# The second gating in groups of two tiles, and 20 instead of 12 zero products behind the second counts

## The chip, the cores and the metric

One core of a Trainium2 chip runs the whole program: pooled attention, a top-2 mixture of experts, a top-1 mixture of experts. The metric is the device time of one execution in microseconds (us), the median of three runs.

## The reference

The change touches the routing of the second mixture: the logits of all 4608 tokens, the expert of each and the numbers that follow from them.

```python
def _moe2_ref(x, w_gate, w_output_gate, w1, w2):      # x: 4608 x 512, gates: 512 x 8, 8 experts
    logits = x @ w_gate
    e_idx = np.argmax(logits, axis=1)
    logits_s = logits - logits.max(-1, keepdims=True)
    probs = np.exp(logits_s)
    probs /= probs.sum(-1, keepdims=True) + 1e-09
    gate_w = probs[np.arange(N), e_idx]
    eom = 1.0 / (1.0 + np.exp(-(x @ w_output_gate)))
    ...                                                # per expert: relu(x @ w1) @ w2
        out[mask] = gate_w[mask, None] * eom[mask, e, None] * ye
```

## The kernel before

The first mixture leaves its result x2 in HBM. The second gating reads x2 back in 36 tiles of 128 tokens: ScalarE issues one transfer per tile into one of six slots; TensorE transposes the tile in four pieces into PSUM (psX and psQ in turn), ScalarE copies it to SBUF, TensorE multiplies it by the two gates (16 columns) into psO, and VectorE copies the logits out. TensorE runs one tile ahead with the transposes, and products of zeros (`fill`, bf16, 512 columns) stand among them; a burst of 46 stands ahead. Behind the gating come the choice of the expert on VectorE, the counts on TensorE, 12 zero products (`keep_warm`), and nine batches that spread the tokens over the tiles of the experts: VectorE, ScalarE and GpSimd make one-hot tiles and TensorE adds up their products (L1174). The tables and the 43 tiles of the second mixture's experts follow. No other work of TensorE lies beside this chain, while GpSimd and the weight queue load and split the next expert's weights.

Of the kernel before, what the change touches and what calls it, by code (L numbers as in the profile page):

```python
# [15 lines left out]
PRIMED = 1  # L16
# [5 lines left out]
DM = H * D  # L22
# [3 lines left out]
E, F = 8, 1024  # L26
P = 128
HP = P // 2
NT = NTOK // P
# [11 lines left out]
M1, M2 = T1 + T1 % 2, T2 + T2 % 2  # L41
OB = 4
KC, FC = DM // P, F // P
# [4 lines left out]
FAR = 3.0e38  # L48
SCORE_SCALE = 1.0 / (POOL * 8.0)
XB = 3  # L50
X2B = 6
BURST = 46
IDLE1, IDLE2 = 12, 12
STIR = 24
WARM_UP = 44
CONSTS = 9
# [6 lines left out]
def moe_kernel(nc, q, k, v, w_gate, w_noise, noise, w1a, w2a, w_gate2, w_out2, w1b, w2b, out):  # L63
    x1 = nc.dram_tensor("x1", (NTOK, DM), F32, kind="Internal").ap()
    pooled_v = nc.dram_tensor("pooled_v", (B, H, SP, D), F32, kind="Internal").ap()
    x2 = nc.dram_tensor("x2", (NTOK + DUMMY, DM), F32, kind="Internal").ap()

    with ExitStack() as ctx:
        def sb(name, shape, dt=F32):
            return ctx.enter_context(nc.sbuf_tensor(name, shape, dt))  # L70

        def sem(name):
            return ctx.enter_context(nc.semaphore(name))
# [3 lines left out]
        ident = sb("ident", [P, P])  # L77
# [12 lines left out]
        gates = sb("gates", [P, 2, KC, 2 * E])  # L90
# [3 lines left out]
        lg = sb("lg", [P, 2 * E, NA])  # L94
# [16 lines left out]
        start = (nc.sbuf_base + 63) // 64 * 64  # L111
        slot_bytes = 2 * CH * 512 * 4

        def area(at):
            place = [at]

            def put(name, shape, dt=F32):
                n = 4
                for s in shape[1:]:
                    n *= s  # L120
                t = nc.alloc_sbuf_tensor_at(name, shape, dt, offset=place[0])
                place[0] += (n + 31) // 32 * 32
                assert place[0] <= nc.sbuf_usable_end, name
                return t
            return put

        put = area(start)
        x2t = put("x2t", [P, X2B, DM])
        put = area(start)
        oh_lo = put("oh_lo", [P, 2, OB, P])  # L130
        oh_eq = put("oh_eq", [P, 2, OB, M1])
        oh_hi = put("oh_hi", [P, 2, OB, 2, M1])
        assert 4 * OB * 2 * (P + 3 * M1) <= X2B * DM * 4
        start += X2B * DM * 4
        put = area(start)
        W = put("W", [P, 2 * 2 * CH, 512], F32R)
        xg = put("xg", [P, 2, DM])
# [4 lines left out]
        hl = put("hl", [P, F], F32R)  # L142
        y = put("y", [P, 2, DM])
        put = area(start + 2 * slot_bytes)
        x2T = put("x2T", [P, 2, DM])
        rt = put("rt", [P, 8, E * NA])
        chosen = put("chosen", [P, E, CW])
        totals = put("totals", [P, E // 2, P])
        put = area(start)
        ring = put("ring", [P, RINGS, CUT, POOL * D])  # L150
        put = area(start + slot_bytes)
# [18 lines left out]
        def ps(name, n):  # L170
            return ctx.enter_context(nc.psum_tensor(name, [P, n, 512], F32))

        psS, psT, psO, psQ, psX = ps("psS", 2), ps("psT", 2), ps("psO", 2), ps("psQ", 1), ps("psX", 1)
# [5 lines left out]
        gates2_loaded = sem("gates2_loaded")  # L179
# [82 lines left out]

        x2_loaded = [sem(f"x2_loaded{i}") for i in range(X2B)]
        g_t_done = sem("g_t_done")
        g_T_ready = sem("g_T_ready")
        g_lg_done = sem("g_lg_done")
        g_copied = sem("g_copied")
# [17 lines left out]
        def xa_use(i):  # L285

            return 5 * (i // J) + i % J // 2
# [280 lines left out]
        def _(act):  # L568
# [38 lines left out]
            for i in range(-4, NA):  # L607
# [29 lines left out]
                if tile(i) and xa_full(i):  # L637
                    act.wait_ge(xa_ready, i + 1 + PRIMED)
                    n, m = xa_use(i) % XB, step // 2 * 2
# [69 lines left out]
            experts(0, T1)  # L709


            def load_x2(i, slot):
                act.dma_start(x2t[:, slot, :], x2[bass.ds(i * P, P)]).then_inc(x2_loaded[slot], 16)

            def copy_x2T(i, par):
                act.wait_ge(g_t_done, i + 1 + PRIMED)
                act.wait_ge(g_lg_done, i - 1 + 2 * PRIMED)
                act.copy(x2T[:, par, :], (psX, psQ)[par][:, 0, :]).then_inc(g_T_ready, 1)

            for par in range(2):  # L720
                act.wait_ge(y_stored[par], 16 * ((T1 + 1 - par) // 2) + 16)
            for i in range(X2B):
                load_x2(i, i)
            with act.Fori(0, NT // X2B - 1) as it:
                for r in range(X2B):
                    copy_x2T(X2B * it + r, r % 2)
                    load_x2(X2B * it + r + X2B, r)
            for i in range(NT - X2B, NT):
                copy_x2T(i, i % 2)

            totals_out(1)
            act.wait_ge(r_abs, 2)
# [11 lines left out]
        def _(dve):  # L744
# [23 lines left out]
            for i in range(-4, NA):  # L768
                if tile(i):
# [17 lines left out]
                    n = xa_use(i)  # L787
# [9 lines left out]
                    c = i - half  # L797
# [38 lines left out]
            def link(ins):  # L836

                links[0] += 1
                ins.then_inc(chain, 1)
                dve.wait_ge(chain, links[0])  # L840
# [8 lines left out]
            def choose(np_, nt, logits, onehot, peak, tmp):  # L849

                k3 = key[0:np_].unsqueeze(2).broadcast_to([np_, E, nt])
                link(dve.tensor_reduce(peak, logits.rearrange("p e i -> p i e"), AX, ALU.max))
                tt(tmp, logits, peak.unsqueeze(1).broadcast_to([np_, E, nt]), ALU.is_equal)
                tt(tmp, tmp, k3, ALU.mult)
                link(dve.tensor_reduce(col[0:np_, 11, 0:nt], tmp.rearrange("p e i -> p i e"), AX, ALU.max))
                tt(onehot, tmp, col[0:np_, 11, 0:nt].unsqueeze(1).broadcast_to([np_, E, nt]), ALU.is_equal)
# [94 lines left out]
            def f96(i):  # L951
                return rt[:, i].rearrange("p (e i) -> p e i", e=E)
# [41 lines left out]
            experts(0, T1)  # L994


            with dve.Fori(0, NT // 2) as it:
                for r in range(2):
                    dve.wait_ge(g_lg_done, 2 * it + r + 1 + 2 * PRIMED)
                    dve.tensor_copy(lg[:, :, bass.ds(2 * it + r, 1)], psO[:, r, 0:2 * E].unsqueeze(2)  # L1000
                                    ).then_inc(g_copied, 1)

            l2, o2 = lg[:, 0:E, 0:NT], lg[:, E:2 * E, 0:NT]
            picked = chosen[:, :, 0:NT]
            link(dve.memset(chosen[:, :, NT:CW], 0.0))
            dve.wait_ge(g_copied, NT + PRIMED)
            choose(P, NT, l2, picked, col[:, 0, 0:NT], f96(3))
            dve.sem_inc(r_chosen, 1)
            dve.tensor_tensor(f96(0), l2, col[:, 0, 0:NT].unsqueeze(1).broadcast_to([P, E, NT]),
# [24 lines left out]
        def _(pe):  # L1034
            for s in (kt_done, vt_done, vw_done, qt_done, s_done, pt_done, pv_done, xT_done, l1_done, hT_done,
                      l2_done, g_t_done, g_lg_done):
                pe.sem_inc(s, PRIMED)
            pe.sem_inc(g_lg_done, PRIMED)
            pe.wait_ge(consts_dve, 3)

            def keep_warm(count, bank):
# [37 lines left out]
            for i in range(-4, NA):  # L1079
# [12 lines left out]
                if tile(i + 3):  # L1092
# [5 lines left out]
                    for n, u, hd in sorted(units(i + 3), key=lambda unit: unit[0] % 4):  # L1098
                        a, c = divmod(n, 4)
                        low, high = sides[a]  # L1100
                        for e, (top, end) in enumerate(sides):
# [3 lines left out]
                                          start=True, stop=True)  # L1105
# [29 lines left out]
                if tile(i + 1):  # L1135
# [7 lines left out]
                    for n, u, hd in units(i + 1):  # L1143
                        for e, (top, end) in enumerate(sides):
                            t = pe.matmul(psO[top:end, u // 4, u % 4 * OW:(u % 4 + 1) * OW],  # L1145
                                          pT[:, u * P + top:u * P + end], vp[:, (2 * pair + e) % 4, hd, :],
                                          start=True, stop=True)
# [106 lines left out]
            def fill(bank, count):  # L1254
                for _ in range(count):
                    pe.matmul(bank, zeros_r[:, 0:P], zeros_r[:, 0:512], start=True, stop=True)

            def transpose_x2(i, load, slot, par, warm):
                pe.wait_ge(x2_loaded[slot], 16 * load + 16)
                pe.wait_ge(g_T_ready, i - 1 + PRIMED)  # L1260
                fill((psX, psQ)[par][:, 0, :], warm)
                for c in range(KC):
                    last = pe.transpose((psX, psQ)[par][:, 0, c * P:(c + 1) * P],
                                        x2t[:, slot, c * P:(c + 1) * P], ident[:])
                last.then_inc(g_t_done, 1)

            def gate(i, par, warm):
                pe.wait_ge(g_T_ready, i + 1 + PRIMED)
                pe.wait_ge(g_copied, i + PRIMED)
                fill(psO[:, par, :], warm)  # L1270
                for c in range(KC):
                    for lo in (0, HP):
                        last = pe.matmul(psO[lo:lo + HP, par, 0:2 * E], x2T[:, par, c * P + lo:c * P + lo + HP],  # L1273
                                         gates[:, 1, c, :], start=(c == 0), stop=(c == KC - 1))
                last.then_inc(g_lg_done, 1)

            pe.wait_ge(gates2_loaded, 32)
            pe.wait_ge(y_ready, T1 + PRIMED)
            fill(psX[:, 0, :], BURST)
            pe.wait_ge(x2_loaded[0], 16)  # L1280
            for c in range(KC):
                last = pe.transpose(psX[:, 0, c * P:(c + 1) * P], x2t[:, 0, c * P:(c + 1) * P], ident[:])
            last.then_inc(g_t_done, 1)
            for r in range(X2B):
                transpose_x2(r + 1, (r + 1) // X2B, (r + 1) % X2B, (r + 1) % 2, 2)
                gate(r, r % 2, 1)
            with pe.Fori(1, NT // X2B - 1) as it:
                for r in range(X2B):
                    transpose_x2(X2B * it + r + 1, it + (r + 1) // X2B, (r + 1) % X2B, (r + 1) % 2, 1)
                    gate(X2B * it + r, r % 2, 0)  # L1290
            for i in range(NT - X2B, NT):
                if i + 1 < NT:
                    transpose_x2(i + 1, (i + 1) // X2B, (i + 1) % X2B, (i + 1) % 2, 1)
                gate(i, i % 2, 0)

            counts(1)
            keep_warm(IDLE2, psT[:, 0, :])
# [32 lines left out]
```

## Time and profile before

| what | before |
|---|---|
| time, median of 3 runs (lowest, highest) | 1912.39 us (1912.3, 1915.65) |
| the profiled execution's own time | 1918.84 us |
| its span in the profile | 1917.1 us |
| PE busy over the span | 1835.8 us (96%) |
| burst of 46 zero products starts | at 1266.38 us |
| first transposes of the second gating | at 1276.30 us |
| last gate product's group starts | at 1327.62 us |
| fillers in the gating beside the burst | 47 |
| DMA busy share, 1276 to 1287 us and 1287 to 1300 us | 0.95 and 0.92 |
| ScalarE's copy of one transposed tile, 128x512 | 0.59 us |
| in one batch of the spread: DVE oh_eq and oh_lo, ACT oh_hi x4, POOL oh_hi | 0.62 and 0.69, 1.00, 0.92 us |
| products of experts in tile 1 of the second mixture start | at 1367.07 us |

Times inside the profile are counted from the start of the span. PE is TensorE's matmuls, PEld its weight loads, DVE VectorE, ACT ScalarE, POOL GpSimd. The granted clock (PEclk) is a share of full speed: 1.00 is 2.4 GHz, 0.50 is 1.2 GHz.

### The profile page before, as it was taken

What the parts mean: (1) busy time and instruction counts of PE and PEld (TensorE: products, weight loads), DVE (VectorE), ACT (ScalarE), POOL (GpSimd) and SP (SyncE); (2) the same over time, 40 slices, a digit from 0 to 9 for tenths busy, and PEclk for the clock granted to TensorE, in tenths of its full rate; (3) what the DMA queues carried; (4) which work ended last, traced back from release to release, by engine and by line L of the source; (5) the groups of instructions that cost most, each with busy time, mean ns of one, the idle gap of its engine ahead of it and who ended that gap; (6) DMA issues with size and microseconds to landing.
All of it is one profiled execution on the core that took longest, in us unless ns stands there. A gap on an engine that the chain in (4) does not pass through costs nothing.

```text
span 1917.1 us, 40875 instructions
## 1 busy us (share of the span) xinstructions
PE 1835.8 (96%) x11631; PEld 1495.7 (78%) x11632; DVE 546.3 (28%) x1196; ACT 498.0 (26%) x904; POOL 855.5 (45%) x842
## 2 busy tenths in 40 slices
PE   6999779999999999999999999999899999999997
PEld 4777567888888888888888888866788888788886
DVE  3565772222222222222222222212422222222221
ACT  2444342222222222222222222223222222122221
POOL 1457147264462633626427263151277637716210
PEclk8999989999999999999999999998799999999999
DMA  7886704243342432424325243154034323413100
GB/s 217 220 248 202 277 12 111 54 93 81 65 105 36 108 66 55 115 40 93 82 38 127 38 108 65 22 155 148 18 112 122 104 79 107 138 40 104 41 28 6
DMA packets 95721, 185.86 MB, mean 97 GB/s; under 512 B 23020, under 2 KB 25068, under 8 KB 95664
## 3 DMA queue, kind: packets, MB, share of 16 engines
q1 hardware_dynamic: 59760, 106.34, 18.6%
q0 software_dynamic: 24672, 58.75, 15.3%
q10 hardware_dynamic: 11232, 19.99, 3.2%
q8 instruction: 38, 0.62, 0.1%
q14 instruction: 19, 0.16, 0.0%
HBM read 138.23 MB, written 52.30 MB: 99 GB/s over the span
## 4 chain that ended last, share of the span: by engine, by line
PE 89%; DVE 3%; issue 2%; DMA 2%; POOL 1%; SPq 1%; ACT 1%; ACTq 0%; POOLq 0%; DVEq 0%
PE psQ L1204 12%; PE psQ L1206 12%; PE psS L1206 12%; PE psS L1205 12%; PE psS L1204 12%; PE psQ L1205 12%; PE psT L1233 5%; PE psX L1195 3%; PE psO L1145 2%; PE psT L1089 1%; PE psO L1273 1%; PE psS L1174 1%; PE psS L1103 1%; PE psT L1043 1%; PE psQ L1120 1%
## 5 line engine op out<-in xcount | busy, mean ns | idle before, releaser
L1204 PE MATMUL psQ<-W,hh 128*128 x976 | 393.3, 403 | 4.9 <-DVE hl L943 3.7
L1204 PE MATMUL psS<-W,xh 128*128 x976 | 391.8, 401 | 6.4 <-DVE xl L924 5.8
L1206 PE MATMUL psS<-W,xl 128*128 x976 | 383.9, 393 | 0.0
L1205 PE MATMUL psS<-W,xh 128*128 x976 | 383.2, 393 | 0.0
L1206 PE MATMUL psQ<-W,hl 128*128 x976 | 382.8, 392 | 0.0
L1205 PE MATMUL psQ<-W,hh 128*128 x976 | 380.9, 390 | 0.0
L522 POOL DMA_INDIRECT x<-y,scol x79 | 126.0, 1595 | 513.7 <-ACT y L687 256.9
L943 DVE TENSOR_TENSOR hl<-psT,hh 128x512 fp32r<-128x512 f32 x244 | 157.2, 686 | 629.0 <-ACT hh L701 629.0
L464 POOL TENSOR_TENSOR W<-raw,W 128x512 f32 x256 | 326.6, 1286 | 0.0
L687 ACT ACTIVATE y<-psQ,w_all 128x512 f32<-128x512 f32 x122 | 83.9, 688 | 618.1 <-PE psQ L1206 618.1
L1204 PEld LDWEIGHTS psS<-W,xh 128*128 128x128 f32 x976 | 184.6, 189 | 43.6 <-issue 7.9
L1206 PEld LDWEIGHTS psQ<-W,hl 128*128 128x128 f32 x976 | 183.5, 188 | 40.9
L1204 PEld LDWEIGHTS psQ<-W,hh 128*128 128x128 f32 x976 | 183.8, 188 | 40.2 <-issue 5.6
L1206 PEld LDWEIGHTS psS<-W,xl 128*128 128x128 f32 x976 | 184.0, 188 | 38.7
L1205 PEld LDWEIGHTS psS<-W,xh 128*128 128x128 f32 x976 | 184.6, 189 | 36.1
L1205 PEld LDWEIGHTS psQ<-W,hh 128*128 128x128 f32 x976 | 184.2, 189 | 35.6
L512 POOL DMA_INDIRECT xg<-x,gcol x122 | 127.3, 1043 | 83.6 <-issue 47.9
L468 POOL CAST W<-raw 128x512 f32 x256 | 154.1, 618 | 19.5 <-DMA raw<-in_moe_w_dram 13.0
L682 ACT CAST xh<-psX 128x512 fp32r<-128x512 f32 x122 | 71.7, 588 | 317.4 <-PE psX L1195 317.4
L527 POOL DMA_INDIRECT out_dram<-y,scol x43 | 44.0, 1023 | 236.7 <-ACT y L687 233.2
L928 DVE COPY scol<-idx_all 128x1 int32 (+1 forms) x122 | 18.7, 153 | 421.1 <-DMA x<-y,scol 324.1
L693 ACT ACTIVATE h<-psS 128x512 f32<-128x512 f32 x122 | 73.1, 599 | 241.3 <-PE psS L1206 241.3
(180 smaller groups left out, 1763.9 us busy)
## 6 DMA issues: line engine op xcount, KB each, us to landing
raw<-in_moe_w_dram SPq DMA_DIRECT2D x256, 256.0 KB, 2.7
ring<-in_k_dram SPq DMA_DIRECT2D x12, 768.0 KB, 6.9
ring<-in_v_dram SPq DMA_DIRECT2D x12, 768.0 KB, 12.2
x<-zeros SPq DMA_DIRECT2D x36, 256.0 KB, 2.9
x2t<-x ACTq DMA_DIRECT2D x36, 256.0 KB, 4.0
x<-xa ACTq DMA_DIRECT2D x16, 512.0 KB, 4.4
qb<-in_q_dram SPq DMA_DIRECT2D x6, 1024.0 KB, 19.0
xg<-x,gcol POOLq DMA_INDIRECT x122, 4.1
```

What stands on the lines that cost most here:

```text
L464: pool.tensor_tensor(lo, raw[:, j, :], high(j), ALU.subtract).then_inc(chunks_split, 1)
L468: pool.tensor_copy(high(j), raw[:, j, :]).then_inc(split_hi, 1)
L512: pool.indirect_dma_start(xg[:, par, :], None, table, ROWS(ap=gcol[:, par:par + 1], axis=0), bounds_check=bound_x, oob_is_err=False).then_ ...
L522: pool.indirect_dma_start(x2, ROWS(ap=scol[:, par:par + 1], axis=0), y[:, par, :], None, bounds_check=bound_y, oob_is_err=True, compute_op ...
L682: act.copy(xh[:], psX[:, 0, :]).then_inc(xh_ready, 1)
L687: act.activation(y[:, par, :], psQ[:, 0, :], ACT.Copy, scale=w_all[:, bass.ds(t, 1)]).then_inc(y_ready, 1)
L693: act.activation(h[:, 0:512], psS[:, 0, :], ACT.Relu).then_inc(relu_act, 1)
L943: dve.tensor_tensor(hl[:, c * 512:(c + 1) * 512], psT[:, c, :], hh[:, c * 512:(c + 1) * 512], ALU.subtract).then_inc(hl_ready, 1)
L1204: pe.matmul(o, a, hi, start=(c == 0), stop=False)
L1205: pe.matmul(o, a, lo, start=False, stop=False)
L1206: last = pe.matmul(o, b_, hi, start=False, stop=(c == count - 1))
L1233: last = pe.transpose(psT[:, c, f * P:(f + 1) * P], h[:, (4 * c + f) * P:(4 * c + f + 1) * P], ident[:])
```

## The change

Two tiles (a duo) share a transfer of 512 KB, a wait, eight transposes, one copy of 128x1024 and one copy of the logits; the transposes go to psT and psS, two banks each, and the logits of a duo to 32 columns of a psO bank. Three slots of two tiles take the place of six of one. All loops of the stage are written out. The fillers go by duo: three each before the transposes of duos 1 to 3, two each before those of duos 4 to 17, 37 in all where there were 47. IDLE2 goes from 12 to 20.

```diff
-X2B = 6
+X2B = 3
+DUOS = NT // 2
-IDLE1, IDLE2 = 12, 12
+IDLE1, IDLE2 = 12, 20
...
-            def load_x2(i, slot):
-                act.dma_start(x2t[:, slot, :], x2[bass.ds(i * P, P)]).then_inc(x2_loaded[slot], 16)
-
-            def copy_x2T(i, par):
-                act.wait_ge(g_t_done, i + 1 + PRIMED)
-                act.wait_ge(g_lg_done, i - 1 + 2 * PRIMED)
-                act.copy(x2T[:, par, :], (psX, psQ)[par][:, 0, :]).then_inc(g_T_ready, 1)
+            def load_x2(n):
+                act.dma_start(x2t[:, n % X2B], x2[2 * n * P:2 * (n + 1) * P].rearrange("(a p) n -> p a n", a=2)
+                              ).then_inc(x2_loaded[n % X2B], 16)
...
+            for n in range(X2B):
+                load_x2(n)
+            for n in range(DUOS):
+                act.wait_ge(g_t_done, n + 1 + PRIMED)
+                act.wait_ge(g_lg_done, max(n - 1, 0) + PRIMED)
+                act.copy(x2T[:, n % 2], (psT, psS)[n % 2][:, :, :]).then_inc(g_T_ready, 1)
+                if n + X2B < DUOS:
+                    load_x2(n + X2B)
...
+            for n in range(DUOS):
+                dve.wait_ge(g_lg_done, n + 1 + PRIMED)
+                dve.tensor_copy(lg[:, :, 2 * n:2 * n + 2], psO[:, n % 2, 0:4 * E].rearrange("p (a e) -> p e a", a=2)
+                                ).then_inc(g_copied, 1)
...
+            def transposes(n, warm):
+                pe.wait_ge(x2_loaded[n % X2B], 16 * (n // X2B + 1))
+                pe.wait_ge(g_T_ready, max(n - 1, 0) + PRIMED)
+                bank = (psT, psS)[n % 2]
+                fill(bank[:, 0, :], warm)
+                for a in range(2):
+                    for c in range(KC):
+                        last = pe.transpose(bank[:, a, c * P:(c + 1) * P], x2t[:, n % X2B, a, c * P:(c + 1) * P], ident[:])
                 last.then_inc(g_t_done, 1)
...
+            def gate(n):
+                pe.wait_ge(g_T_ready, n + 1 + PRIMED)
+                pe.wait_ge(g_copied, max(n - 1, 0) + PRIMED)
+                for a in range(2):
+                    for c in range(KC):
+                        for lo in (0, HP):
+                            last = pe.matmul(psO[lo:lo + HP, n % 2, a * 2 * E:(a + 1) * 2 * E],
+                                             x2T[:, n % 2, a, c * P + lo:c * P + lo + HP],
+                                             gates[:, 1, c, :], start=(c == 0), stop=(c == KC - 1))
                 last.then_inc(g_lg_done, 1)
...
+            fill(psT[:, 0, :], BURST)
+            transposes(0, 0)
+            for n in range(DUOS):
+                if n + 1 < DUOS:
+                    transposes(n + 1, 3 if n < 3 else 2)
+                gate(n)
 
             counts(1)
             keep_warm(IDLE2, psT[:, 0, :])
```

## Rows read from the trace of the kernel before

**Rows 1.** Timeline, second gating: start us, us, engine, operation [idle before <-releaser].
```profile
1277.76 0.60 PE L1256 MATMUL psQ<-zeros_r 128*128 128x512 bf16 x2 [0.86 <-DMA x2t<-x]
...
1301.15 0.65 PE L1273 MATMUL psO<-gates,x2T 128*64 128x16 f32 x16
...
1301.72 0.39 PE L1256 MATMUL psQ<-zeros_r 128*128 128x512 bf16 x1
...
1301.95 0.60 PE L1263 MATMUL psQ<-ident,x2t 128*128 128x128 f32 x4
...
1302.48 0.65 PE L1273 MATMUL psO<-gates,x2T 128*64 128x16 f32 x16
```

**Rows 2.** Timeline, the zero products behind the second counts, and the spread.
```profile
1336.09 5.05 PE L1043 MATMUL psT<-zeros_r 128*128 128x512 bf16 x12
...
1343.40 15.06 PE L1174 MATMUL psS<-oh_hi,oh_lo 128*128 128x88 f32 x72 [2.08 <-ACT oh_hi L658]
```

**Rows 3.** Windows of TensorE: stretch us, PE busy (instructions), PEclk, DMA share, GB/s.
```profile
1344.00:1345.00 1.00, 1.00 (x7) 0.57 0.00 0
```

More of the change, by code:

```diff
@@ L127, in moe_kernel @@
         put = area(start)
-        x2t = put("x2t", [P, X2B, DM])
+        x2t = put("x2t", [P, X2B, 2, DM])
         put = area(start)
@@ L132, in moe_kernel @@
         oh_hi = put("oh_hi", [P, 2, OB, 2, M1])
-        assert 4 * OB * 2 * (P + 3 * M1) <= X2B * DM * 4
-        start += X2B * DM * 4
+        assert 4 * OB * 2 * (P + 3 * M1) <= 2 * X2B * DM * 4
+        start += 2 * X2B * DM * 4
         put = area(start)
@@ L144, in moe_kernel @@
         put = area(start + 2 * slot_bytes)
-        x2T = put("x2T", [P, 2, DM])
+        x2T = put("x2T", [P, 2, 2, DM])
         rt = put("rt", [P, 8, E * NA])
@@ L709, in _ @@
             experts(0, T1)
-            def load_x2(i, slot):
-                act.dma_start(x2t[:, slot, :], x2[bass.ds(i * P, P)]).then_inc(x2_loaded[slot], 16)
-            def copy_x2T(i, par):
-                act.wait_ge(g_t_done, i + 1 + PRIMED)
-                act.wait_ge(g_lg_done, i - 1 + 2 * PRIMED)
-                act.copy(x2T[:, par, :], (psX, psQ)[par][:, 0, :]).then_inc(g_T_ready, 1)
+            def load_x2(n):
+                act.dma_start(x2t[:, n % X2B], x2[2 * n * P:2 * (n + 1) * P].rearrange("(a p) n -> p a n", a=2)
+                              ).then_inc(x2_loaded[n % X2B], 16)
             for par in range(2):
                 act.wait_ge(y_stored[par], 16 * ((T1 + 1 - par) // 2) + 16)
[L722 to L729, printed above, removed]
+            for n in range(X2B):
[6 more added lines that the diff above has]
+                    load_x2(n + X2B)
             totals_out(1)
@@ L994, in _ @@
             experts(0, T1)
[L997 to L1001, printed above, removed]
+            for n in range(DUOS):
+                dve.wait_ge(g_lg_done, n + 1 + PRIMED)
+                dve.tensor_copy(lg[:, :, 2 * n:2 * n + 2], psO[:, n % 2, 0:4 * E].rearrange("p (a e) -> p e a", a=2)
+                                ).then_inc(g_copied, 1)
             l2, o2 = lg[:, 0:E, 0:NT], lg[:, E:2 * E, 0:NT]
@@ L1005, in _ @@
             link(dve.memset(chosen[:, :, NT:CW], 0.0))
-            dve.wait_ge(g_copied, NT + PRIMED)
+            dve.wait_ge(g_copied, DUOS + PRIMED)
             choose(P, NT, l2, picked, col[:, 0, 0:NT], f96(3))
@@ L1037, in _ @@
                 pe.sem_inc(s, PRIMED)
-            pe.sem_inc(g_lg_done, PRIMED)
             pe.wait_ge(consts_dve, 3)
@@ L1256, in fill @@
                     pe.matmul(bank, zeros_r[:, 0:P], zeros_r[:, 0:512], start=True, stop=True)
[L1258 to L1264, printed above, removed]
-                last.then_inc(g_t_done, 1)
@@ L1267, in gate @@
[L1267 to L1274, printed above, removed]
+            def transposes(n, warm):
[6 more added lines that the diff above has]
+                        last = pe.transpose(bank[:, a, c * P:(c + 1) * P], x2t[:, n % X2B, a, c * P:(c + 1) * P], ident[:])
+                last.then_inc(g_t_done, 1)
@@ L1275, in gate @@
                 last.then_inc(g_lg_done, 1)
-            pe.wait_ge(gates2_loaded, 32)
             pe.wait_ge(y_ready, T1 + PRIMED)
[L1279 to L1294, printed above, removed]
+            fill(psT[:, 0, :], BURST)
+            transposes(0, 0)
```

## The prediction

> TensorE bounds the second gating: in the steady part one tile takes 1.33 us from gate group to gate group, 0.57 us of it the 16 gate products, 0.23 the filler, 0.53 the four transposes with what follows them [rows 1]. Transposes are 0.11 us apart, so about 0.1 of that 0.53 is a gap before the gate group. ScalarE's copy (0.59 us) and VectorE's are hidden.
>
> The change leaves products, transposes and bytes alone. A duo pays that gap once instead of twice: 2.55 us for 2.67, some 2 us over 18 duos. Ten fillers fewer give 2 us more. At the start TensorE waited until 1277.76 us for the second tile [rows 1]; the first duo needs both tiles before any transpose, and the next duo two more, which I put at 2 us lost against 1.5 us of fillers and work that hid there; with DMA 0.92 to 0.95 busy I add 0.5 us. The copy of 1024 columns, about 1.05 us, fits under a gate group and transposes. The stage should end about 3 us earlier.
>
> The zero products: 12 took 5.05 us, mostly at the half clock, and then TensorE idled 2.08 us before the spread [rows 2], in whose first microseconds the clock fell back to 0.57 and then 0.50 [rows 3]. Eight more run at the full clock, 0.22 us each, 1.7 us inside that idle time, so they delay nothing. If the clock then holds, a batch is bound by the one-hot tiles, about 1.36 us instead of 1.70, worth 2.7 us over nine batches; it may hold only for a part, so I count 1.8.
>
> Sum: 3.0 + 1.8 = 4.8 us less, 1907.6 us.
>
> The strongest way to the slower side: transfers of 512 KB with three slots come late while weights load, TensorE idles in each early duo, its clock falls to 0.50 and five duos run 2 us longer, about 1918 us.
>
> I give 1907.6 us, range 1904 to 1911.5; chances 0.66 faster by over 0.2%, 0.27 within 0.2%, 0.07 slower.

## The result and the profile after

| what | before | after |
|---|---|---|
| time, median (lowest to highest), 6 runs each | 1914.02 us (1911.64 to 1918.56) | 1906.24 us (1902.24 to 1912.17) |
| ratio to before, 95% interval | | 0.9962 [0.9946, 0.9978] |
| the profiled execution's own time | 1918.84 us | 1912.17 us |
| its span | 1917.1 us | 1910.5 us |
| ScalarE's last scaling of y in the first mixture starts | 1265.54 us | 1258.82 us |
| last copy of logits starts | 1328.42 us | 1321.87 us |
| first product of the spread starts | 1343.40 us | 1336.19 us |
| closing product of the spread starts | 1358.26 us | 1350.52 us |
| first expert product of the second mixture starts | 1367.07 us | 1359.33 us |

The kernel became faster by 0.38%. The two profiles alone don't show why. Their spans differ by 6.6 us, but the last scaling of y, which ends code that the change leaves alone, starts 6.72 us earlier already. From there to the first expert product, the stretch that holds the whole change (the stage, below), the two differ by 1.02 us only: 101.53 and 100.51 us. The profiled execution after is also the slowest of its six.

The timeline of the kernel after (start, duration, operation, idle time and its releaser) answers to [rows 1]. First its steady part:

```profile
1294.80 1.11 PE L1269 MATMUL psO<-gates,x2T 128*64 128x16 f32 x32
...
1295.84 0.60 PE L1251 MATMUL psT<-zeros_r 128*128 128x512 bf16 x2
...
1296.29 1.04 PE L1260 MATMUL psT<-ident,x2t 128*128 128x128 f32 x8
1297.25 1.11 PE L1269 MATMUL psO<-gates,x2T 128*64 128x16 f32 x32
...
1300.30 0.60 PE L1251 MATMUL psS<-zeros_r 128*128 128x512 bf16 x2 [1.94 <-DMA x2t<-x]
1300.75 1.73 PE L1260 MATMUL psS<-ident,x2t 128*128 128x128 f32 x8
1302.41 1.90 PE L1269 MATMUL psO<-gates,x2T 128*64 128x16 f32 x32
...
1306.91 1.48 PE L1269 MATMUL psO<-gates,x2T 128*64 128x16 f32 x32
...
1309.73 1.11 PE L1269 MATMUL psO<-gates,x2T 128*64 128x16 f32 x32
```

A duo takes 2.45 us from gate group to gate group (1294.80 to 1297.25); two tiles took 2.67 before. Then a transfer comes late, TensorE idles 1.94 us, and the next gate groups take 1.90 and 1.48 us where 1.11 is the rule. The windows (stretch, busy time and instructions of PE, PEld, DVE, ACT and POOL, then PEclk, DMA share, GB/s) say why:

```profile
1295.00:1300.00 5.00, 3.36 (x74) 2.88 (x70) 0.39 (x2) 1.93 (x2) 3.02 (x3) 1.00 1.00 286
1300.00:1305.00 5.00, 4.70 (x44) 3.73 (x45) 0.19 (x1) 1.01 (x1) 0.00 (x0) 0.59 0.73 248
1305.00:1310.00 5.00, 5.00 (x61) 4.21 (x59) 0.19 (x1) 1.18 (x2) 0.00 (x0) 0.72 0.51 146
```

The clock fell to half behind the idle time. The transposes of duos 4 to 17 start at 1281.19 to 1318.58 us, 13 steps in 37.39 us; at 2.455 us, the mean of undisturbed steps, they would take 31.9. So 5.5 us were lost to late transfers (1.94 us of idle time here and 0.30 for an earlier one) and to the clock behind one of them.

Behind the counts, the timeline of the kernel after answers to [rows 2]:

```profile
1328.90 4.48 PE L1038 MATMUL psT<-zeros_r 128*128 128x512 bf16 x20
...
1336.19 14.53 PE L1169 MATMUL psS<-oh_hi,oh_lo 128*128 128x88 f32 x72 [2.62 <-ACT oh_hi L659]
```

Twenty products took less time than the twelve did, since the clock had risen just before them (0.88 in the first window below), and TensorE idled 2.62 us, longer than before. The windows of TensorE, of which the last four answer to [rows 3]:

```profile
1328.00:1329.00 1.00, 1.00 (x10) 0.88 0.00 0
...
1336.00:1337.00 1.00, 0.81 (x7) 1.00 0.00 0
1337.00:1338.00 1.00, 0.96 (x9) 1.00 0.00 0
1338.00:1339.00 1.00, 0.92 (x7) 0.74 0.02 8
1339.00:1340.00 1.00, 1.00 (x6) 0.50 0.00 0
```

The clock fell in the spread as before, so the spread gained only 0.5 us. Neither half of the change shows its worth in this execution.

### The profile page after: what moved, and what is told of

Same layout as the page of the kernel before. It is cut to its first block, busy times and chain, and to the rows that moved or that the text cites. A ratio compares the mean times of both kernels' runs of the same rounds, so it can differ in the third digit from the quotient of the medians.

```text
span 1910.5 us, 40519 instructions
## 1 busy us (share of the span) xinstructions
PE 1832.1 (96%) x11629; PEld 1494.1 (78%) x11630; DVE 543.4 (28%) x1178; ACT 495.1 (26%) x886; POOL 855.6 (45%) x842
## 4 chain that ended last, share of the span: by engine, by line
PE 88%; DVE 3%; DMA 3%; issue 2%; SPq 1%; POOL 1%; ACT 1%; ACTq 0%; POOLq 0%; DVEq 0%
PE psQ L1199 12%; PE psQ L1201 12%; PE psS L1201 12%; PE psQ L1200 12%; PE psS L1200 12%; PE psS L1199 12%; PE psT L1228 5%; PE psX L1190 3%; PE psO L1140 2%; PE psT L1084 1%; DMA x2t<-x 1%; PE psS L1098 1%; PE psS L1169 1%; PE psT L1038 1%; PE psQ L1115 1%
## 5 line engine op out<-in xcount | busy, mean ns | idle before, releaser
L513 POOL DMA_INDIRECT xg<-x,gcol x122 | 127.3, 1044 | 83.9 <-issue 48.7
```

Of the source, the lines that this page charges most:

```text
L513: pool.indirect_dma_start(xg[:, par, :], None, table, ROWS(ap=gcol[:, par:par + 1], axis=0), bounds_check=bound_x, oob_is_err=False).then_ ...
```

## The experiments

Each profile is read by the stage, from ScalarE's last scaling of y to the first expert product, in four stretches. Times are us.

| kernel | gating, to the last copy of logits | to the first spread product | spread | to the first expert product | stage |
|---|---|---|---|---|---|
| before | 62.88 | 14.98 | 14.86 | 8.81 | 101.53 |
| after | 63.05 | 14.32 | 14.33 | 8.81 | 100.51 |
| the changed kernel once more | 62.38 | 14.44 | 15.43 | 8.81 | 101.06 |
| duos and fillers, 12 zero products | 63.62 | 14.97 | 15.42 | 8.82 | 102.83 |
| kernel before, 20 zero products | 63.83 | 15.00 | 10.23 | 8.56 | 97.62 |
| kernel before, 35 fillers | 61.25 | 15.00 | 15.42 | 8.82 | 100.49 |
| changed kernel, 32 zero products | 57.24 | 16.49 | 10.19 | 8.57 | 92.49 |
| changed kernel, four slots | 57.01 | 14.96 | 10.23 | 8.57 | 90.77 |

Every run also has its span and its mean granted clock. Their product is the clock that TensorE was granted, in us at full speed; span less that is what the half clock cost in granted time. The mean clock is recorded to 0.001, which is 1.9 us of such a span, so differences of about 2 us in these two columns are weak evidence. A mean clock of 0.977 or more is used as the sign of a spread at full speed: the three profiles that have one held the clock through the spread, the five with 0.975 or less lost it; in the runs without a trace this is inferred. The last two kernels were measured beside another set of the kernel before (9 runs, median 1914.17 us), and their ratios go by that one. The medians, each column by itself:

| kernel (runs) | time | span | granted | span less granted | runs with a mean clock of 0.977 or more |
|---|---|---|---|---|---|
| before (27) | 1913.59 | 1911.9 | 1862.8 | 47.8 | 1 |
| changed kernel, both sets (13) | 1904.88 | 1903.2 | 1862.6 | 41.9 | 10 |
| duos and fillers, 12 zero products (10) | 1910.10 | 1908.4 | 1858.9 | 49.6 | 0 |
| kernel before, 20 zero products (10) | 1909.09 | 1907.4 | 1867.8 | 41.0 | 7 |
| kernel before, 35 fillers (10) | 1910.96 | 1909.3 | 1860.5 | 48.7 | 0 |
| changed kernel, 32 zero products (5) | 1906.41 | 1904.7 | 1865.7 | 38.1 | 5 |
| changed kernel, four slots (5) | 1904.42 | 1902.7 | 1860.8 | 41.9 | 4 |

### The changed kernel once more

> The changed kernel itself, profiled once more. The stage is counted from the start of ScalarE's last scaling of the first mixture's output to the first expert product of the second mixture: 101.5 us before, 100.5 us in the first profile of the changed kernel, where a transfer that came 1.94 us late and the half clock behind it cost 5.5 us. Theory (the gating is shorter, the late transfer was chance): the stage takes about 95.0 us and the ratio is 0.996 to 0.997. Rival A (the late transfer belongs to three slots of 512 KB and comes every time): 100.5 us again, and the time measured came from ahead of the stage, where the two first profiles differ by 6.7 us in code that the change leaves alone.

Measured: 1904.73 us against 1913.59, ratio 0.9941 [0.9920, 0.9961]. The profiled execution, at 1914.12 us again the slowest of its set, has a stage of 101.06 us: two transfers came late beyond the start, one in front of a fall of the clock, and the clock fell in the spread. TensorE's timeline:

```profile
1289.00 1.02 PE L1251 MATMUL psT<-zeros_r 128*128 128x512 bf16 x2 [1.50 <-DMA x2t<-x]
1289.81 1.92 PE L1260 MATMUL psT<-ident,x2t 128*128 128x128 f32 x8
...
1307.03 0.60 PE L1251 MATMUL psT<-zeros_r 128*128 128x512 bf16 x2 [1.56 <-DMA x2t<-x]
```

Behind the second of them the clock stayed at 1.00. So the gain is confirmed in the time, and my word that the late transfer was chance is not borne out; the stage of 95.0 us was missed, and 101.06 lies by Rival A's 100.5. The other six executions took 1902.9 to 1904.9 us at mean clocks of 0.977 to 0.980, the profiled one 1914.1 at 0.974: it isn't typical of its kernel.

### Duos and fillers alone

```diff
-IDLE1, IDLE2 = 12, 20
+IDLE1, IDLE2 = 12, 12
```

> The changed kernel with 12 zero products behind the second counts as before, so grouping and fillers alone. Theory: the gating gives nearly all, stage about 96 us without a late transfer, 1.2 us over the changed kernel. Rival B (the eight further zero products give most): stage about 100 us. Rival A: 101.7 us.

Measured: 1910.10 us, ratio 0.9978 [0.9963, 0.9992]. Its profile shows the gating at its worst: TensorE idled 1.82 and 2.74 us for the first two duos, and the clock was 0.58 from 1276 to 1284 us. The spread ran at the half clock. The stage of 102.83 us missed the theory and both rivals; Rival A's 101.7 was nearest. The ten runs need 3.9 us less granted clock than before and lose 1.8 us more to the half clock. In the time, grouping and fillers are worth 3.5 us of the 8.9, and the other 5.4 are gone with the eight products.

### Twenty zero products alone

```diff
-IDLE1, IDLE2 = 12, 12
+IDLE1, IDLE2 = 12, 20
```

(in the kernel before)

> The kernel before with 20 zero products behind the second counts, nothing else. Theory: the stretch from the last copy of logits to the first expert product falls from 38.65 us by 0.5 to 1.2 us, the clock holding for about two microseconds of the spread, so the stage takes about 100.5 us and the time is within 0.1%. Rival B: the clock holds through the spread, which falls from 15 to about 12.3 us, and the stage is 98 us or less.

Measured: 1909.09 us, ratio 0.9980 [0.9960, 1.0001]. My theory of 0.5 to 1.2 us fell in the profile: the stretch from the last copy of logits to the first expert product took 33.79 us for 38.65, and the stage of 97.62 us is Rival B's. The timeline and the windows of TensorE:

```profile
1329.93 6.09 PE L1043 MATMUL psT<-zeros_r 128*128 128x512 bf16 x20
...
1337.26 10.39 PE L1174 MATMUL psS<-oh_hi,oh_lo 128*128 128x88 f32 x72 [1.05 <-ACT oh_hi L658]
```

```profile
1337.00:1339.00 2.00, 1.70 (x14) 1.00 0.00 0
1339.00:1341.00 2.00, 1.84 (x15) 1.00 0.00 0
1341.00:1343.00 2.00, 1.94 (x16) 1.00 0.00 0
1343.00:1345.00 2.00, 1.85 (x15) 1.00 0.01 4
1345.00:1347.00 2.00, 1.88 (x16) 1.00 0.03 8
```

Here the clock rose later, the products took 6.09 us, TensorE idled 1.05 us, and the clock stayed at 1.00 through all nine batches. The spread took 10.23 us for 14.86, and seven of ten runs have the high mean clock, where one of 27 has it before. The late rise isn't what held the clock: it rose late in the profile with the duos alone and 12 products too (0.55 in the window from 1333 to 1334 us, 1.00 behind it), TensorE then idled 2.53 us, and the clock fell.

TensorE is 85 to 97% busy here, and in the batches from 1337 to 1341 us GpSimd waits 0.28 to 0.30 us for VectorE's oh_eq; what sets the pace is VectorE, whose one-hot tiles follow one another without idle time (its timeline):

```profile
1337.79 0.61 DVE L827 TENSOR_TENSOR oh_eq<-iota_row,col 128x176 f32<-128x176 f32 x1
1338.39 0.69 DVE L831 TENSOR_TENSOR oh_lo<-iota_row,col 128x512 f32<-128x512 f32 x1
1339.00 0.62 DVE L827 TENSOR_TENSOR oh_eq<-iota_row,col 128x176 f32<-128x176 f32 x1
1339.54 0.68 DVE L831 TENSOR_TENSOR oh_lo<-iota_row,col 128x512 f32<-128x512 f32 x1
1340.14 0.61 DVE L827 TENSOR_TENSOR oh_eq<-iota_row,col 128x176 f32<-128x176 f32 x1
```

### Fewer fillers, tiles one by one

```diff
-                transpose_x2(r + 1, (r + 1) // X2B, (r + 1) % X2B, (r + 1) % 2, 2)
-                gate(r, r % 2, 1)
+                transpose_x2(r + 1, (r + 1) // X2B, (r + 1) % X2B, (r + 1) % 2, 1)
+                gate(r, r % 2, 0)
```

(in the kernel before, for the first six tiles)

> The kernel before with one filler before each tile's transposes from the first on and none before the first six gate groups: 35 fillers beside the burst instead of 47 (the duos have 37), tiles one by one. Theory: 12 fillers of 0.217 us, so 2.6 us less, stage about 98.9 us, and the rest of the gain is the grouping's, 0.2 us per duo. Rival C (fillers are all of it): stage about 95 us. Rival D (without them the first tiles run into late transfers and TensorE waits instead): stage 101 us.

Measured: 1910.96 us, ratio 0.9988 [0.9964, 1.0011], which can't be told from no change. The gating took 61.25 us, 1.6 less than in the profile before and 2.6 less than in the one with 20 zero products, whose gating is the same code; the granted clock fell by 2.3 us. TensorE waited 1.04 us for a transfer in the early tiles, so part of the 2.6 us of fillers may have turned into a wait. The stage of 100.49 us lies nearest to Rival D. Fillers are not all of the gating's gain.

### Thirty-two zero products, and four slots

```diff
-IDLE1, IDLE2 = 12, 20
+IDLE1, IDLE2 = 12, 32
```

> The changed kernel with 32 zero products behind the second counts instead of 20, so that TensorE stands idle under 1 us before the spread where 2.6 us were idle in both profiles of the changed kernel. Theory (the idle time is what lets the clock fall): the spread runs at 1.00 to its end and takes 10 to 10.5 us from its first product instead of 14.3 to 15.4; where the clock had risen early nothing is delayed, where it rises late the products end up to 1.5 us after the one-hot tiles are there; the median is within 0.1% of the changed kernel's, and its own profiled execution no longer stands some 8 us over the others. Rival (the products of 88 columns let the clock fall by themselves): the clock still falls within 4 us of the spread's start and the spread takes 14 us or more.

Measured: 1906.41 us, ratio 0.9955 [0.9938, 0.9972], 0.09% over the changed kernel's 1904.73, which was measured beside the other set. So 32 products are not shown to be faster than 20, nor slower. TensorE's timeline and windows:

```profile
1323.24 8.84 PE L1038 MATMUL psT<-zeros_r 128*128 128x512 bf16 x32
...
1332.10 1.95 PE L1169 MATMUL psS<-oh_hi,oh_lo 128*128 128x88 f32 x16
1334.37 8.08 PE L1169 MATMUL psS<-oh_hi,oh_lo 128*128 128x88 f32 x56 [0.32 <-ACT oh_hi L659]
```

```profile
1330.00:1332.00 2.00, 2.00 (x12) 1.00 0.00 0
1332.00:1334.00 2.00, 2.00 (x19) 1.00 0.00 0
1334.00:1336.00 2.00, 1.59 (x13) 1.00 0.02 4
1336.00:1338.00 2.00, 1.88 (x15) 1.00 0.00 0
1338.00:1340.00 2.00, 1.91 (x16) 1.00 0.00 0
```

With no idle time ahead, the same thin products of 88 columns keep the full clock: here the idle time lets it fall, not they by themselves. In this profile the clock rose late, some 8 us behind the start of the counts; no profile shows 32 products behind an early rise, but all five runs have a mean clock of 0.978 or more. The price is the 1.5 us by which the spread starts later than in the kernel with four slots.

```diff
-X2B = 3
+X2B = 4
...
+        def x2_slot(n):
+            if n % X2B < X2B - 1:
+                return x2t[:, n % X2B]
+            return lg2[:].rearrange("p a e i -> p (a e i)")[:, 0:2 * DM].rearrange("p (a n) -> p a n", a=2)
```

> The changed kernel with four slots of two tiles for x2t instead of three (the fourth lies in a buffer that only the first routing uses), nothing else. Theory (a transfer of 512 KB lands 5 us after its issue in the median and 8 in the worst case, and with three slots it has only 6.3 us): beyond the first two duos TensorE waits for no transfer, the clock stays at 1.00 through the gating, and the gating takes 57 to 60 us from the last scaling of y to the last copy of logits instead of 62.4 to 63.6. Rival (the memory is too busy beside the weight loads, however early the transfers are asked for): the same total of waits, gating 62 us or more.

Measured: 1904.42 us, ratio 0.9947 [0.9922, 0.9972]. In its profile TensorE waited only for the first two duos, and the gating took 57.01 us. TensorE's timeline and windows:

```profile
1273.76 1.09 PE L1265 MATMUL psT<-ident,x2t 128*128 128x128 f32 x8 [1.12 <-DMA x2t<-x]
1275.16 0.82 PE L1256 MATMUL psS<-zeros_r 128*128 128x512 bf16 x3 [0.31 <-DMA x2t<-x]
...
1326.43 6.28 PE L1043 MATMUL psT<-zeros_r 128*128 128x512 bf16 x20
...
1333.76 10.39 PE L1174 MATMUL psS<-oh_hi,oh_lo 128*128 128x88 f32 x72 [0.87 <-ACT oh_hi L664]
```

```profile
1276.00:1281.00 5.00, 5.00 (x86) 1.00 1.03 387
1286.00:1291.00 5.00, 5.00 (x87) 1.00 0.85 302
1296.00:1301.00 5.00, 5.00 (x87) 1.00 0.97 327
```

The DMA engines are as busy as before, so busy engines don't make the waits by themselves. But the profile with 32 zero products had three slots, no late transfer beyond the start and 57.24 us. With three slots two of four profiles have transfers 1.5 to 1.9 us late in mid-stage and a third has the second duo's 2.74 us late; with four slots the only profile has neither, and the time with four is the changed kernel's within its spread: that the fourth slot cures the waits is likely, not shown.

## Why the prediction came out as it did

The main cause of the measured outcome is twofold, and both parts lie in TensorE's path. Grouping with fewer fillers makes the gating shorter: 57.0 and 57.2 us in the two profiles in which no wait of TensorE for a transfer was longer than 1.12 us, for 62.9 before. The further zero products keep the clock at 1.00 through the spread of the tokens, which then takes 10.2 us for 14.9. In the time, grouping and fewer fillers alone gave 1910.10 us for 1913.59 (ratio 0.9978); eight more zero products alone gave 1909.09 us (ratio 0.9980, an interval that touches no change); both together gave 1904.73 us in the same comparison (ratio 0.9941). The two alone sum to 0.42% where both together gave 0.59%, a difference that their intervals allow. The first set of the changed kernel gave 0.9962.

The prediction was 4.8 us less, 1907.6 us: 3.0 for grouping and fillers, 1.8 for the zero products. The side and the range held; measured were 7.8 us less in the first medians and 8.9 in the second comparison. The mechanisms were those named. The term that was mis-sized is that of the zero products: 1.8 us forecast, 4.5 measured alone and 5.4 on top of the duos. That the gating's 3.0 came near the 3.5 of the duos and fillers alone is partly luck, since two errors stand against each other: without long waits for transfers the gating gains nearly twice as much, and late transfers, which the sum left out, take some of it back.

- A duo was to take 2.55 us for 2.67, since a gap of 0.1 us ahead of the gate group is paid once instead of twice. It took 2.455. Eight transposes up to the gate group took 0.97 us where twice four took 1.06, and the gate group of 32 took 1.04 where twice 16 took 1.14: the change from transposes to gate products costs about 0.1 us and so does the change back to fillers, and I had priced one of the two. Over 17 steps that is 3.7 us, not 2. The Trainium skill, page "TensorEngine Tiling (Array Packing)", section "Key Properties", says that changing the tiling mode drains TensorE. The gate products load 64 columns of weights, the transposes and fillers 128, and the 0.1 us stand where the one kind follows the other and not between fillers and transposes, so the trace agrees with it; that a drain is what fills the 0.1 us no run here shows.
- Ten fewer fillers were put at 2 us. Twelve fewer alone took 2.3 us of granted clock out and 1.6 us out of one gating; their time, 1910.96 us, can't be told from no change. The term fits these numbers, but no run proves it.
- The start was to cost 1 us on balance beside the fillers. Where no wait for a transfer was longer than 1.12 us, the gating took 57.0 and 57.2 us for 62.9, so 5.6 to 5.9 us less where I had 3 (another profile of the old gating has 63.8, which makes it more). Grouping and fillers make about 5.9 of that by the two terms above, so the start cost next to nothing: an estimate from these profiles.
- Late transfers that make TensorE idle and pull the clock to half were only the strongest way to the slower side, at 1918 us. They did come, in three of four profiles with three slots: idle times of 1.5 to 2.7 us, the clock at 0.57 to 0.59 in the windows behind three of them, a gating of 62.4 to 63.6 us, hardly shorter than before if at all. A transfer of 512 KB landed 5.2 us after its issue in the median and 8.2 at worst in the profile after, where one of 256 KB took 4.0 and 6.6. Three slots of two tiles and six of one hold the same bytes, but the larger transfer is asked for only about 5.8 us ahead of its use (from its issue to the duo's fillers), the smaller one was about 7.0 us ahead: in these two profiles the worst landing fits the one and not the other. That is an argument and no rule: in two further profiles of the old gating 256 KB took 7.7 and 8.2 us at worst, with waits of 0.3 to 1.0 us near the start and none behind it. This belonged into the sum as a share of the executions, not into a single sentence.
- The zero products were to be worth 2.7 us if the clock held through the spread, and 1.8 as a mean. When it holds, the spread takes 10.2 us for 14.9, so 4.6 us, and it seems to have held in ten of 13 executions (by the mean clock), so the mean is nearer 3.5 than 1.8: an estimate. The step that failed is the 1.36 us per batch: I had added the durations of VectorE's two one-hot tiles, 0.62 and 0.69. Their starts are closer than their durations, 0.54 to 0.61 us apart, and the batch took 10.23 / 9 = 1.14 us. The working had a slip as well: nine batches at 1.36 for 1.70 would give 3.1 us, not 2.7.
- That the eight products run "at the full clock" and fit the idle time was true in the profile after and was the wrong way to look at it. There all twenty ran at full clock, took 4.48 us, and left 2.62 us idle; the clock fell. Where the clock rose later, twenty took 6.1 to 6.3 us, left 0.9 to 1.1 us idle, and the clock held. Before, duos alone and fewer fillers left 2.1 to 2.7 us and lost it each time; with 32 products nothing was idle ahead of the spread and it held. Ten of 13 executions of the changed kernel have a mean clock of 0.977 or more, one of 27 before, none of ten with the duos alone.

So one kernel has executions with and without the held clock, and its time spreads by it. The Trainium skill, page "TensorE: Matmul & The Clock Gate", section "Part 1: The HAM clock gate", says that the point of change differs from run to run, since the period over which activity is watched isn't started by the kernel; the traces agree: with the same 20 products the clock rose some 3.2 us behind the start of the counts in one profile and within the zero products, some 8 us behind it, in another.

What stays open: why the profiled executions of the changed kernel are the slowest of their sets both times. Either profiling delays some transfer and shifts the clock, or it was chance in two of two; no run here parts them. The share of late transfers in the runs without a trace isn't known either. That the fourth slot cures the waits is likely and not shown: with four slots the kernel took 1904.42 us (ratio 0.9947 to its own comparison), as with three.

## What to carry to other kernels

Align two profiles at the last event ahead of the change before you compare spans: here they differed by 6.7 us in code that nobody had touched, and by 1.0 us in the stage that had changed. Where a fill of zero products is to bridge a gap, size it for the case in which all of them run at the full clock, and set the delay of the other case (1.5 us with 32) against what the clock is worth (4.6 us here); in the time, 32 products did no better than 20. Before a transfer is doubled in size at the same number of bytes in flight, compare its worst landing time with the time from its issue to its use (8.2 us against 5.8 here).

## What was not expected of the hardware

- The spread's products of 88 columns ran at 1.00 to their end where they began so with little idle time ahead (at most 1.05 us, three profiles). Where the clock had fallen among them, in the profile after, TensorE was busy with them from 1339 to 1351 us at 0.50 without a rise.
- More zero products can end earlier than fewer: 20 in 4.48 us, 12 in 5.05, by the moment at which the clock rose.
- Two successive one-hot operations of VectorE with durations of 0.62 and 0.69 us start 0.54 to 0.61 us apart, so durations of one engine may not be added up to a period.
